# A tile's rows loaded in blocks of 128 bytes and transposed by one VectorE operation

## The edit

Before, one DMA loads the 128 rows of a tile as they stand. After, four DMAs (XQ) load them: each 32 x 32 block of the tile is put where a transpose within blocks of 32 x 32 completes the transpose of the whole tile, so each piece is 32 floats, 128 bytes. VectorE then transposes xr into a new tile XB in SBUF, for tile j + 1 at the beginning of its work on tile j. ScalarE and VectorE make XTH and XTL from XB and not from PSUM; ScalarE waits for the last hidden matmul of the tile before (s_h), as XTH is overwritten. TensorE's row_tile is gone, and GpSimd's wait counts the four DMAs of each load.

```diff
@@ -145,10 +145,11 @@
         (XT,), _ = region(after_gu, ("XT", [P, DC, GT], F32))
 
         expert_work = max(after_norm, after_attention)
-        (xr, y_out, XTH, XTL, hr, hTH, hTL), _ = region(
+        (xr, y_out, XTH, XTL, hr, hTH, hTL, XB), _ = region(
             expert_work, ("xr", [P, DM], F32), ("y_out", [P, 2, DM], F32), ("XTH", [P, DC, P], F32R), ("XTL", [P, DC, P], F32R),
             ("hr", [P, F1], F32),
-            ("hTH", [P, FC1, P], F32R), ("hTL", [P, FC1, P], F32R))
+            ("hTH", [P, FC1, P], F32R), ("hTL", [P, FC1, P], F32R),
+            ("XB", [P, DC * P], F32))
 
         (WOH, WOL, XFH, XFL), _ = region(
             par_at[0], ("WOH", [P, FC2, DM], F32R), ("WOL", [P, FC2, DM], F32R),
@@ -185,6 +186,8 @@
 
         TB, TWOS_FROM = P // 32, 7
         MORE = B - DC
+
+        XQ = P // 32
 
         start_at = []
         PIECES = 4
@@ -372,7 +375,12 @@
                 return sp.value_load(xrow_i[0:1, bass.ds(j, 1)], min_val=0, max_val=E * REG - P)
 
             def load_rows(row):
-                sp.dma_start(xr[:, :], x_sorted[bass.ds(row, P), :]).then_inc(s_xin, 16)
+
+
+                for i in range(XQ):
+                    sp.dma_start(xr[32 * i:32 * i + 32, :].rearrange("s (q t f) -> s q t f", q=DC, f=32),
+                                 x_sorted[bass.ds(row, P), :].rearrange("(t s) (q i f) -> s q t i f", s=32, i=XQ, f=32)
+                                 [:, :, :, i, :]).then_inc(s_xin, 16)
 
             first_row = row_of(0)
             sp.wait_ge(s_zt, 16 * E)
@@ -567,7 +575,7 @@
             pool.wait_ge(s_gate, 1)
             pool.wait_ge(s_kh, NT + 2)
             pool.wait_ge(s_rku, NT + 1)
-            pool.wait_ge(s_xin, 32)
+            pool.wait_ge(s_xin, 32 * XQ)
             for raw, src in zip(gate_and_value(GU_raw), (w_gate, w_val)):
                 pool.dma_start(raw, src.rearrange("(c p) n -> p c n", p=P)).then_inc(s_gur, 16)
             for t in range(NT):
@@ -673,9 +681,12 @@
             act.wait_ge(s_lm, 1)
             act.activation(junk3[:, :, :], zz[:, :, :], ACT.Exp).then_inc(s_ex, 1)
 
-            def rows_high(j):
+            def rows_high(j, made=None):
                 act.wait_ge(s_xp, j + 1)
-                act.copy(XTH[:, :, :], cut(bank[6], DC, P)).then_inc(s_xh, 1)
+                if made is not None:
+
+                    act.wait_ge(s_h, made)
+                act.copy(XTH[:, :, :], XB[:, :].rearrange("p (q t) -> p q t", q=DC)).then_inc(s_xh, 1)
 
             rows_high(0)
 
@@ -684,7 +695,7 @@
                     act.wait_ge(s_ht, QUARTERS * j + k + 1)
                     act.copy(hTH[:, 2 * k:2 * k + 2, :], cut(bank[T_BANK[k]], 2, P)).then_inc(s_hh, 1)
                     if k == 1:
-                        rows_high(j + 1)
+                        rows_high(j + 1, 2 * j + 2)
                 if piece is not None:
                     act.wait_ge(s_gur, 32)
                     cols = bass.ds(GU_N // GU_SLICES * piece, GU_N // GU_SLICES)
@@ -993,14 +1004,21 @@
             dve.reciprocal(mt[:, :, 0:1], se[:, :].unsqueeze(2)).then_inc(s_gate, 1)
 
 
+            def rows_transposed(j):
+                dve.wait_ge(s_xin, 16 * XQ * (j + 1))
+                dve.transpose(XB[:, :], xr[:, :]).then_inc(s_xp, 1)
+
             def rows_low(j):
                 dve.wait_ge(s_xh, j + 1)
-                dve.tensor_tensor(XTL[:, :, :], cut(bank[6], DC, P), XTH[:, :, :], ALU.subtract)\
-                    .then_inc(s_xl, 1)
-
+                dve.tensor_tensor(XTL[:, :, :], XB[:, :].rearrange("p (q t) -> p q t", q=DC), XTH[:, :, :],
+                                  ALU.subtract).then_inc(s_xl, 1)
+
+            rows_transposed(0)
             rows_low(0)
 
             def tile(j, piece):
+                dve.wait_ge(s_xl, j + 1)
+                rows_transposed(j + 1)
                 for q in range(2):
                     dve.wait_ge(s_h, 2 * j + q + 1)
                     quarters = (2 * q, 2 * q + 1)
@@ -1250,20 +1268,12 @@
             keep_warm(10)
 
 
-            def row_tile(j):
-                pe.wait_ge(s_xin, 16 * (j + 1))
-                for q in range(DC):
-                    mm = pe.transpose(bank[6][:, q * P:(q + 1) * P], xr[:, q * P:(q + 1) * P],
-                                      ident[:, :])
-                mm.then_inc(s_xp, 1)
-
             pe.wait_ge(s_slot, CH)
             keep_warm(30)
             for i in range(B):
                 pe.wait_ge(s_scat[i], 16 * CH)
                 keep_warm(8)
             keep_warm(8)
-            row_tile(0)
             keep_warm(14)
             pe.wait_ge(s_lgc, 1)
 
@@ -1303,7 +1313,6 @@
                 hidden(1, 3, 5)
                 hidden_transposes(1)
                 hidden(1, 5, 3 * DC).then_inc(s_h, 1)
-                row_tile(j + 1)
                 pe.wait_ge(s_yo, j + 1)
                 outputs(0, 1)
                 hidden_transposes(2)
```

## What the kernel has to compute

```python
def _attn_ref(r, k, v, w, u):                # r, k, v: (4, 8, 768, 48), float32
    for t in range(S):
        kt, vt, rt = (k[:, :, t], v[:, :, t], r[:, :, t])
        cur = np.einsum('bhd,bhe->bhde', u[None] * kt, vt)
        y[:, :, t] = np.einsum('bhd,bhde->bhe', rt, state + cur)
        state = w[None, :, :, None] * state + np.einsum('bhd,bhe->bhde', kt, vt)

def _moe_ref(x, expert_emb, tau, w1, w2):    # x: (3072, 384), 8 experts, hidden 1024
    ...
    expert_idx = np.argmax(logits, axis=1)
    ...
    for e in range(E):
        mask = expert_idx == e
        h = np.maximum(x[mask] @ w1[e], 0.0)
        out[mask] = gate_w[mask, None] * (h @ w2[e])

def _moe2_ref(x, w_gate, w_val, w_out, rms_g):   # 384 -> 1536 -> 384
    rms = np.sqrt(np.mean(x * x, axis=-1, keepdims=True) + 1e-06)
    xn = x / rms * rms_g
    g = xn @ w_gate
    silu = g * (1.0 / (1.0 + np.exp(-g)))
    val = xn @ w_val
    return (silu * val @ w_out).astype(np.float32)
```

## Where the time went without the edit

| | |
|---|---|
| time, median of 3 | 908.14 us (907.75 to 908.17) |
| the profiled execution's own time | 906.15 us |
| its span | 904.6 us |
| TensorE, matmuls busy | 885.2 us (98%) |
| VectorE busy | 487.1 us (54%) |
| ScalarE busy | 275.6 us (30%) |
| GpSimd busy | 318.2 us (35%) |
| DMA | 41262 packets, 99.29 MB |
| of it queue q0 (GpSimd's loads) | 19184 packets, 52.92 MB, 16.7% of 16 engines' span |
| XTL (L998), 28 instructions | first start 186.4 us, last 447.0 us |
| mean granted TensorE clock | 0.995 |

### Its profile

How to read it: one execution, slowest core, us unless ns; L and a number is a source line. 1 busy time by engine, 2 the same in 40 slices (tenths; PEclk the granted TensorE clock), 3 DMA queues, 4 the chain that set the end, 5 groups by cost and what they waited for, 6 DMA issues and landing times.

```text
span 904.6 us, 15640 instructions
## 1 busy us (share of the span) xinstructions
PE 885.2 (98%) x5272; PEld 794.6 (88%) x5273; DVE 487.1 (54%) x977; ACT 275.6 (30%) x566; POOL 318.2 (35%) x280
## 2 busy tenths in 40 slices
PE   7899999999999999999999999999999999999996
PEld 7899999978888888888888988998898898898886
DVE  6588888753556454546347526714814833752430
ACT  3333233222332232243244134215225314321320
POOL 6478888757657553867400000010010010000001
PEclk9899999999999999999999999999999999999999
DMA  7575454263775573875310100010010010000000
GB/s 303 206 267 187 152 183 150 106 245 84 260 238 194 200 254 124 299 251 169 132 36 1 53 17 0 4 65 0 0 68 1 0 61 9 0 17 19 0 9 27
DMA packets 41262, 99.29 MB, mean 110 GB/s; under 512 B 5832, under 2 KB 23504, under 8 KB 41232
## 3 DMA queue, kind: packets, MB, share of 16 engines
q0 software_dynamic: 19184, 52.92, 16.7%
q1 hardware_dynamic: 19872, 42.84, 14.3%
q10 hardware_dynamic: 2176, 3.15, 1.0%
HBM read 82.55 MB, written 16.34 MB: 109 GB/s over the span
## 4 chain that ended last, share of the span: by engine, by line
PE 48%; issue 40%; DMA 4%; DVE 4%; POOL 2%; ACT 1%; SPq 1%; DVEq 0%; POOLq 0%; ACTq 0%
PE bank L1279 12%; PE bank L1127 6%; PE bank L1128 6%; PE bank L1129 6%; PE bank L1233 4%; PE bank L1230 3%; PE bank L1286 3%; DMA out<-Ob,tok_u 3%; PE bank L1211 2%; DMA W_raw<-in_moe_w 2%; POOL out L593 2%; PE bank L1224 2%; PE bank L1170 1%; PE bank L1153 1%; PE bank L1256 1%
## 5 line engine op out<-in xcount | busy, mean ns | idle before, releaser
L593 POOL DMA_INDIRECT out<-Ob,tok_u x24 | 23.6, 984 | 436.0 <-ACT Ob L745 436.0
L1097 DVE TENSOR_TENSOR tt<-bank,hf 128x512 f32<-128x512 f32 x72 | 49.7, 691 | 197.1 <-ACT hf L729 196.4
L1127 PE MATMUL bank<-XFH,GU_high 128*128 128x512 f32 x396 | 154.0, 389 | 0.0
L1128 PE MATMUL bank<-XFL,GU_high 128*128 128x512 f32 x396 | 154.0, 389 | 0.0
L1129 PE MATMUL bank<-XFH,GU_low 128*128 128x512 f32 x396 | 154.0, 389 | 0.0
L1129 PE MATMUL bank<-WOH,HTL 128*128 128x384 f32 x288 | 96.3, 334 | 0.0
L1127 PE MATMUL bank<-WOH,HTH 128*128 128x384 f32 x288 | 96.3, 334 | 0.0
L1128 PE MATMUL bank<-WOL,HTH 128*128 128x384 f32 x288 | 96.2, 334 | 0.0
L495 POOL TENSOR_TENSOR W_low<-W_raw,W_high 128x1536 fp32r<-128x1536 f32 (+2 forms) x24 | 85.0, 3550 | 22.7 <-DMA W_high<-in_moe_w 21.4
L731 ACT CAST HTH<-hf 128x512 fp32r<-128x512 f32 x72 | 44.7, 621 | 155.5 <-DVE hf L1103 155.5
L1127 PEld LDWEIGHTS bank<-XFH,GU_high 128*128 128x128 f32 x396 | 74.3, 188 | 15.5
(11 more groups left out here) (222 smaller groups left out, 1739.7 us busy)
## 6 DMA issues: line engine op xcount, KB each, us to landing
tok<-in_rkv SPq DMA_DIRECT2D x26, 576.0 KB, 4.1
W_raw<-in_moe_w POOLq DMA_DIRECT2D x12, 768.0 KB, 12.9
W_high<-in_moe_w POOLq DMA_DIRECT2D x12, 768.0 KB, 14.9
Rt<-in_r_t SPq DMA_DIRECT2D x26, 256.0 KB, 4.4
W_raw<-in_moe_w POOLq DMA_DIRECT2D x6, 1024.0 KB, 8.4
W_high<-in_moe_w POOLq DMA_DIRECT2D x6, 1024.0 KB, 10.5
xr<-x_sorted SPq DMA_DIRECT2D x28, 192.0 KB, 5.1
y_sorted<-y_out SPq DMA_DIRECT2D x27, 192.0 KB, 4.1
```

Source lines behind the costliest of these rows:

```text
L593: pool.indirect_dma_start(out=out, out_offset=bass.IndirectOffsetOnAxis(ap=tok_u[:, row_tile:row_tile + 1], axis=0), in_=Ob[:, t % 2, :], ...
L1097: dve.tensor_tensor(tt[:, :], bank[f % 2][:, :], hf[:, f % 2, :], ALU.mult)\
L1127: pe.matmul(dst, lh, rh, start=first, stop=False)
L1128: pe.matmul(dst, lh, rl, start=False, stop=False)
```

## Expected

TensorE was taken to bound the expert stage, 27 tiles of 9.65 us. From 908.1 us, less 2.7 gained, plus 20 for late loads and 5 at the start, it predicted about 930 us, range 908 to 975.

## Measured

New time over old: 1.0988, so slower.

| | before | after |
|---|---|---|
| time, median of four runs each | 907.94 us | 997.91 us |
| ratio, 95% interval | | 1.0988 (1.0968 to 1.1007) |
| span of the profiled execution | 904.6 us | 996.5 us |
| mean granted TensorE clock | 0.995 | 0.953 |
| packets under 512 bytes | 5832 | 50185 |

From the page after: the span, the granted clock in 40 slices, two DMA queues (packets, MB, share of 16 engines) and the loads of xr.

The account below looks back on a forecast made before the run.

Parts of the forecast that it names:

- the price of a late load: Expert stage, tiles whose row loads meet weight loads: 2 to 4 us each, some 20 us in all.
- The number of late tiles: Expert stage: about eight tiles have their row loads fall while weights load.
- The mechanism: DMA engines while weights load: each of 96 small row packets an engine waits a turn behind a q0 weight packet.
- 12 us of turns: Row load beside weights: 96 turns behind q0 packets of 126 ns on average, 12 us before the pieces themselves.
- The gain: TensorE, each tile: of 0.24 us of transposes removed, 0.1 us stays, 2.7 us in all; most becomes waiting for VectorE.
- The start: First tile: longer load, transpose and split in series, and tile 1's rows must land before its ReLU: 5 us.
- The second reason: Start of the expert stage: tile 1's rows must land before the first tile's ReLU; part of the 5 us.
- VectorE has room: VectorE, each tile: it can take on the added transpose of about 0.57 us.
- The strongest other side: Expert stage: pieces land within a period everywhere, 27 x 0.24 less 1.5 us at the start, 903 us; faster given 0.10.

## Looking back

### Why the prediction was wrong: the direction held, a late load was priced at a quarter

The forecast was 930 us, 908 to 975; the kernel took 997.9.

- **Main cause.** A tile's rows come as 1536 packets of 128 bytes in place of 128 of 1536, 96 on each DMA engine, and while weights load each packet takes a turn behind one of theirs. In one late load 1704 packets passed beside 1719 of the weights in 12.8 us, 120 ns each against 31 ns alone. With the pieces alone put back to whole rows the kernel took 932.7 us in place of 997.9; with the pieces alone put into the old kernel it took 980.5 in place of 907 (one run). With most of the weight loads taken away it took 952.8 (one run), and the six row loads that had been late beside them were late no more.
- **The step that failed** is the price of a late load, "at 2 to 4 us each this costs some 20 us". The number of late tiles, about eight, was right, though the prediction gives no working for it. The mechanism was right too, and 12 us of turns "before the pieces themselves" was close to the 12.8 measured, pieces included. But each late tile cost 10.9 us on average, 87.4 us in all. The price is about what 12 us of turns leave over the 9 us that a tile hides; the way from the issue to the first packet and from the last to the transpose is not in it. In the load that was looked at, the transpose started 17.7 us after the first issue: 4.4 us went by before the first packet (1.4 with nothing beside it; why it is more beside weights stays open), then 12.8 us of packets, then about half a microsecond. TensorE stood 8.5 us, not 3; over the eight late tiles it stood 70.6 us.
- **A term left out**: TensorE came back from a stand at a granted clock of 0.53 (0.50 behind another), and its matmuls started 0.43 us apart in place of 0.235. That is 1.5 us a stall, some 12 us in eight. Waits and clock make 83 of the 87.4 us; the other 5 are not traced.
- **The gain** was sized right. Of the 0.24 us a tile that the three transposes held in TensorE's stream, 0.11 stayed in an undisturbed tile (0.1 forecast); the rest became a wait for the ReLU, whose distance to the next transposes is 0.48 us as before.
- **The start** was forecast at 5 us, from the first tile's longer load, transpose and split and from tile 1's rows, which had to land before its ReLU. It cost 7.4: the first split starts 2.6 us later and the first tile is 4.8 us longer. The second reason did not bind: those rows were transposed at 193.24, and the ReLU at 196.84 waited for TensorE. What did was left out: SyncE, which lets TensorE begin a tile after it has issued the next one's loads, took 2.9 us to issue four. TensorE began 3.1 us behind the end of the split, and then at half the clock.
- **"VectorE has room"** was read from its busy share and the 0.57 us of a transpose, which took 0.576. It missed where the operand lies. XTL, VectorE's split, read one input from PSUM before and reads both from SBUF now, and beside a GpSimd operation it is then held until about the end of that: it took up to 2.7 us after the change, 3.5 with whole rows in four loads. In the kernel after, the late rows hide most of this: TensorE waits 0.7 us for XTL. With VectorE's transpose and one load of whole rows the kernel took 923.2 us, 16 over the old one; with the transposed rows in PSUM 917.1, and XTL was back at 0.55 us. The runs of these two overlap, so that the operand's place costs 6 us of the 16 is likely and not shown beyond the noise. Four loads of whole rows in place of one cost another 9.5 us.
- **The strongest other side**, 903 us with the pieces landing within a period everywhere and all of the 0.24 us kept, held for the landing of loads with idle queues (packets over in about 3 us); it fell at the eight loads beside weights, and of the 0.24 us only 0.11 stayed.

Open: the ten microseconds that stay with one load and PSUM. Its trace places them at the start and in three tiles where VectorE waited 4.2 to 6.2 us for rows, but no run parts whether the place of that wait, ahead of the ReLU, or the moment of the load is the cause.

### What to carry to other kernels

Price a load that is cut into small pieces at the moments when another queue is full: here 96 packets on an engine at some 120 ns each, where they took 31 ns alone. Then take its whole way from the first issue to the operation that waits for it (17.7 us here), compare that with what this operation can hide (some 9 us), and add the slower clock behind each stand (1.5 us). An operation moved off the busiest engine gains only as far as the next dependency allows (here 0.11 of 0.24 us), and an operand moved from PSUM to SBUF on VectorE can be held by GpSimd (2.68 us in place of 0.55). An engine that issues more loads also does later whatever it signals behind them (here 3.1 us at the first tile).

### What the runs showed of the hardware that was not expected

- Two queues with packets of very different size shared the engines packet for packet (1704 to 1719), so the one with 128-byte packets moved 0.35 MB while the other moved 4.34 MB.
- The same split took 2.68 us with two SBUF inputs and 0.55 us with one of them in PSUM, beside the same GpSimd operation of 2.39 us.
- VectorE's transpose of 128 x 384 floats took 576 ns into SBUF and 592 into PSUM (medians), about as long as one of 32 x 384 (570).
